# Gathering the first dense block's rows once the slots in use are stored, and turning them right behind the last expert product

### What is the reference?

```python
x = attn_out.transpose(0, 2, 1, 3).reshape(2304, 512)     # tokens after attention
e_idx = argmax(x @ w_gate, axis=1)                        # expert of each token
gate_w = softmax(x @ w_gate)[token, e_idx]                # shapes: N, D, E, F = 2304, 512, 8, 1024
eom = 1.0 / (1.0 + exp(-(x @ w_output_gate)))
for e in range(8):
    h = maximum(x[mask] @ w1[e], 0.0)
    out[mask] = gate_w[mask] * eom[mask, e] * (h @ w2[e])
h = out @ w_in                                            # 512 -> 2048
g = h - tanh(h)
result = g @ w_out                                        # 2048 -> 512
```

### Which lines change?

The gather of block 0 no longer waits for all 25 slots but for those in use. DVE counts the unused slots of either parity in the routing stage and turns the counts into two thresholds (`used_i`); POOL loads them as register values, waits for the stores up to them, and gathers ahead of its two splits of `w_out`. `yg` gets a home behind `y_sb` that nothing else uses. ACT multiplies block 0's rows by their gates, behind its rounding of `w_out`. PE turns them behind the last `down`: it waits that the last `split_x` has left bank `turned0`, and uses the banks `turned1`, `mix`, `turned0`, so that `average` stays with the copy of the last slot. Since the dense buffers now reach down to `y_sb`, ACT's first write of `big` waits for the last even store and PE's first `second` for the last copy. `y_sorted` rows of the seven slots from 18 on are first filled with zeros by seven stores of 256 KB, one in each of the head pairs 2 to 8 of the attention stage, since the gather may run while later slots are unwritten.

```diff
+        used_i = sb("used_i", [P, 2], I32)
+        unused2 = sb("unused2", [P, 2], F32)
...
         y_sb = sb("y_sb", [P, 2, DM], F32)
+        beside_yg = place[0]
+        yg = sb("yg", [P, TT, DM], F32)
         assert place[0] <= 229368
         place[0] = place_of(RING - 1)
-        yg = sb("yg", [P, TT, DM], F32)
...
-        first_turn = [t_ps[1], o_ps[0], o_ps[1]]
+        first_turn = [t_ps[1], o_ps[1], t_ps[0]]
...
+                if 2 <= n < 2 + SLOTS - N // P:
+                    sp.dma_start(ys[(N // P + n - 2) * P:(N // P + n - 1) * P, :], zeros[:, :]).then_inc(zero_out, 16)
...
-            sp.wait_ge(zero_out, 16)
+            sp.wait_ge(zero_out, 16 * (SLOTS - N // P + 1))
...
+            pool.sem_inc(g_lo_ok, 2)
+            used = [pool.value_load(used_i[0:1, r:r + 1], min_val=16, max_val=16 * ((SLOTS + 1 - r) // 2 + 1)) for r in range(2)]
+            for r in range(2):
+                pool.wait_ge(y_out[r], used[r])
+                pool.sem_inc(used_out, 1)
+            gather(0)
             w_out_low(0, 4)
             w_out_low(4, 8)
             pool.wait_ge(xin_ok[(TABLE - 1) % XIN], 16 * ((TABLE - 1) // XIN + 1))
             for r in range(2):
                 pool.wait_ge(y_out[r], 16 * ((SLOTS + 1 - r) // 2 + 1))
-            pool.sem_inc(g_lo_ok, 2)
-            gather(0)
...
+                if t == 0:
+                    act.wait_ge(y_out[0], 16 * ((SLOTS + 1) // 2 + 1))
                 act.activation(big[:, t % 2, :], sq[:, t % 2, :], ACT.Relu, bias=shift[:, 1:2]).then_inc(act_ff, 1)
...
+            for r in range(TT):
+                b, i = TOKENS[r]
+                act.wait_ge(first_in[r], 16)
+                act.activation(yg[:, r, :], yg[:, r, :], ACT.Copy, scale=gate[:, b * QT + i:b * QT + i + 1]).then_inc(gated, 1)
...
+            rs(dve.tensor_reduce(unused2[:, :], unused[:, 0:SLOTS + 1].rearrange("p (k two) -> p two k", two=2), AX.X, ALU.add))
+            dve.tensor_scalar(used_i[:, :], unused2[:, :], -16.0, 16.0 * ((SLOTS + 1) // 2 + 1), ALU.mult, ALU.add)
...
-                dve.wait_ge(gathered if j else first_in[r], 16 * TT * j if j else 16)
+                dve.wait_ge(gathered, 16 * TT * j)
...
-            gate_y(0, 0)
-            gate_y(0, 1)
-            first_yt(0)
-            gate_y(0, 2)
-            first_yt(1)
-            first_yt(2)
+            for r in range(TT):
+                first_yt(r)
...
+                    if t == 0 and r == 0:
+                        pe.wait_ge(y_ok, SLOTS + 1)
...
+            pe.wait_ge(xt_ok, SLOTS + 1)
             for r in range(TT):
                 pe.wait_ge(gated, r + 1)
```

More of the change, by code:

```diff
@@ L202, in build @@
         big = sb("big", [P, 2, TB], F32)
-        assert place[0] <= 229368, place[0]
+        assert place[0] <= beside_yg, place[0]
         def bank(name):
@@ L252, in build @@
         y_out = [sem("y_out0"), sem("y_out1")]
+        used_out = sem("used_out")
         win_ok, wout_ok = sem("win_ok"), sem("wout_ok")
@@ L538, in w_out_low @@
                 pool.tensor_tensor(w_out_lo[:, a:z, :], w_out_sb[:, a:z, :], w_out_hi[:, a:z, :].bitcast(F32), ALU.subtract).then_inc(wo_lo, 1)
[L540 to L544, removed]
             def gather(j):
@@ L554, in _ @@
             pool.sem_inc(g_lo_ok, 2)
+            used = [pool.value_load(used_i[0:1, r:r + 1], min_val=16, max_val=16 * ((SLOTS + 1 - r) // 2 + 1)) for r in range(2)]
+            for r in range(2):
+                pool.wait_ge(y_out[r], used[r])
+                pool.sem_inc(used_out, 1)
             gather(0)
+            w_out_low(0, 4)
+            w_out_low(4, 8)
+            pool.wait_ge(xin_ok[(TABLE - 1) % XIN], 16 * ((TABLE - 1) // XIN + 1))
+            for r in range(2):
+                pool.wait_ge(y_out[r], 16 * ((SLOTS + 1 - r) // 2 + 1))
             for j in range(BLOCKS):
```

### Where does the old version spend its time?

The page is one execution under the profiler, slowest core; times in us unless marked ns, Lnnn a source line. Parts: engine busy times, 40 slices in busy tenths (PEclk is TensorE's granted clock), DMA queues, the critical chain, the costliest instruction groups (busy, mean ns, idle before and its releaser), DMA issues.

```text
span 1047.7 us, 16574 instructions
## 1 busy us (share of the span) xinstructions
PE 977.0 (93%) x5377; PEld 813.5 (78%) x5378; DVE 647.6 (62%) x1242; ACT 501.9 (48%) x1042; POOL 473.3 (45%) x334
## 2 busy tenths in 40 slices
PE   3999989999549999999999969999999999999998
PEld 2667758577438888888888848899999999999997
DVE  3687776877624544444454426777777777777764
ACT  5777776776152120022112026556565565565554
POOL 5565585774589642067337045432232232322221
PEclk9999999999759999999999988999999999999999
DMA  9455565431576342155391111010010020100001
GB/s 207 123 150 138 155 197 140 134 100 33 194 263 253 134 151 100 42 214 184 120 365 47 49 44 38 1 31 31 1 61 1 1 61 1 31 31 1 31 1 31
DMA packets 50000, 101.81 MB, mean 97 GB/s; under 512 B 7312, under 2 KB 16528, under 8 KB 49424
## 3 DMA queue, kind: packets, MB, share of 16 engines
q1 hardware_dynamic: 33408, 54.85, 18.1%
q10 hardware_dynamic: 13616, 36.70, 9.7%
q0 software_dynamic: 2912, 9.44, 2.9%
HBM read 82.62 MB, written 18.35 MB: 96 GB/s over the span
## 4 chain that ended last, share of the span: by engine, by line
PE 76%; DVE 6%; DMA 2%; issue 1%; POOL 1%; ACT 0%; SPq 0%; DVEq 0%; POOLq 0%; ACTq 0%
PE scores L1414 6%; PE scores L1416 6%; PE scores L1415 6%; PE scores L1356 4%; PE average L1369 4%; PE scores L1358 4%; PE average L1371 4%; PE scores L1357 4%; PE average L1370 4%; PE average L1248 2%; PE average L1429 2%; PE mix L1430 2%; PE turned L1429 2%; PE average L1430 2%; PE turned L1430 2%; PE mix L1429 2%
## 5 line engine op out<-in xcount | busy, mean ns | idle before, releaser
L563 POOL TENSOR_TENSOR g_lo<-g,g_hi 128x384 fp32r<-128x384 f32 x96 | 97.7, 1018 | 279.0 <-ACT g_hi L764 278.5
L529 POOL TENSOR_TENSOR ring<-ring 128x2048 fp32r<-128x2048 f32 x30 | 137.2, 4605 | 109.8 <-ACT ring L706 106.0
L706 ACT ACTIVATE ring<-ring 128x2048 fp32r<-128x2048 f32 x30 | 55.7, 1907 | 183.5 <-PE average L1371 81.7
L1414 PE MATMUL scores<-yt_hi,w_in_hi 128*128 128x384 f32 x384 | 131.8, 343 | 1.5 <-DVE yt_lo L1111 1.5
L1416 PE MATMUL scores<-yt_hi,w_in_lo 128*128 128x384 f32 x384 | 130.1, 339 | 0.0
L1415 PE MATMUL scores<-yt_lo,w_in_hi 128*128 128x384 f32 x384 | 129.8, 338 | 0.0
L756 ACT ACTIVATE sq<-scores 128x384 f32<-128x384 f32 x96 | 47.2, 491 | 165.8 <-PE scores L1416 165.8
L1103 DVE COPY_PREDICATED ser<-big,th 128x384 f32<-128x384 int32 x96 | 118.9, 1239 | 3.3
L1098 DVE TENSOR_TENSOR ser<-ser,sq 128x384 f32<-128x384 f32 x96 | 55.9, 582 | 98.0 <-ACT ser L759 98.0
L589 ACT ACTIVATE prob<-scores,nmx 128x128 f32<-128x128 f32 (+3 forms) x128 | 66.3, 524 | 45.8 <-DVE nmx L835 45.4
L1356 PE MATMUL scores<-ring,xt_hi 128*128 x200 | 81.2, 406 | 3.1 <-DVE xt_lo L1047 3.1
(11 more groups left out here) (252 smaller groups left out, 2478.6 us busy)
## 6 DMA issues: line engine op xcount, KB each, us to landing
ring<-in_w ACTq DMA_DIRECT2D x13, 2048.0 KB, 9.1
q_sb<-in_qt SPq DMA_DIRECT2D x48, 288.0 KB, 4.4
k_sb<-in_kt SPq DMA_DIRECT2D x32, 288.0 KB, 4.2
xin<-x_sorted SPq DMA_DIRECT2D x27, 256.0 KB, 2.7
y_sorted<-y_sb SPq DMA_DIRECT2D x25, 256.0 KB, 2.1
v_sb<-in_v SPq DMA_DIRECT2D x16, 256.0 KB, 2.8
ring<-in_w SPq DMA_DIRECT2D x8, 512.0 KB, 4.2
w_out_sb<-in_w_out ACTq DMA_DIRECT2D x1, 4096.0 KB, 15.9
```

Of the source, the lines that this page charges most:

```text
L529: pool.tensor_tensor(ring[:, ring_at(k), 1, part], ring[:, ring_at(k), 1, part].bitcast(F32), ring[:, ring_at(k), 0, part].bitcast(F32), A ...
L563: pool.tensor_tensor(g_lo[:, t % GRING, :], g32[:, t % 2, :], g_hi[:, t % GRING, :].bitcast(F32), ALU.subtract).then_inc(g_lo_ok, 1)
L1414: mm(ff_h(t), w_h, yt_hi[:, j % 2, c, :], start=c == 0, stop=False)
```

### What were the times without the change?

| | us |
|---|---|
| median of three runs | 1049.17 |
| the three runs | 1049.51, 1047.05, 1049.17 |
| the profiled execution, its own time | 1049.49 |
| its span | 1047.7 |
| PE busy | 977.0 (93% of the span) |
| DVE busy | 647.6 (62%) |
| ACT busy | 501.9 (48%) |
| POOL busy | 473.3 (45%) |

### Faster or slower?

Faster: a run takes 1.0% less time than it did.

The changed kernel takes 1037.82 us (median of four runs, 1035.68 to 1038.67), the kernel before 1048.24 beside it: ratio 0.9897, 95% interval 0.9885 to 0.9908, so 9.6 to 12.1 us are gained; the medians lie 10.4 us apart. The forecast was 1039.1, within 1036.0 to 1041.5, and 10.4 us. The profiled execution took 1038.67 us with a span of 1036.8; against the profiled execution of before that is 10.9 us of span.

What follows compares the result with a forecast made beforehand. PE bounds the kernel, but waits in a 13.1 us gap before the dense stage, on the gather behind the last slot's store. Saving 10.05 (gap) + 0.37 (clock) = 10.4 us from 1049.49 gave 1039.1, range 1036.0 to 1041.5.

Steps and rivals of the forecast that it cites:

- The slots in use: Routing: the reference's token counts per expert fill 22 slots of 128 rows; slots 22, 23 and 24 hold no token.
- Rival C: Gather before the dense stage: POOL still waits for slot 24, time within 0.5 us of 1049.5; chance 0.03.
- Part 1: POOL during the expert stage: first gather issued at 588.5, third landed at about 594.3, in POOL's idle time; cost 0.
- Part 2: ACT behind its rounding of `w_out`: three gating copies of 0.60 us, done at 612.5, wanted at 619.8; cost nothing.
- Part 3: Last expert product to first dense product: turning, rounding and subtracting end sooner, start at 622.98 against 633.05; 10.05 us saved.
- Part 4: First dense products: clock falls near 623.50 for 3.40 us, costing 1.70 us instead of 2.07; 0.37 us gained.
- Rival A: Gap before the dense products: the clock stays up, 12.1 us saved, 1037.4 us; chance 0.36.
- Part 5: Dense stage behind the first product: everything moves with it; POOL's next gather and the new waits make nothing late.
- Parts 6 and 7: Routing: two added DVE operations, 0.4 us, hidden; attention: seven stores of zeros, bounds 0 to 20.2 us; both taken as 0.
- The sum: Whole kernel: 10.05 + 0.37 = 10.4 us saved from the profiled 1049.49, giving 1039.1; chance 0.52.

Runs made afterwards that it cites:

- wait_all: The changed kernel, but POOL waits for the stores of all 25 slots before the first gather: 1049.31 us, against 1048.18 for the kernel before.
- the longer gap: The changed kernel with three additional DVE copies between its copy of slot 24 and the first subtraction: 1038.59 us, against 1047.86 for the kernel before.
- the repetition: The changed kernel run once more, unaltered: 1037.39 us, against 1048.18 for the kernel before.
- pad: The kernel before with an unused 64-byte tile in SBUF ahead of the work buffers, shifting them: 1047.92 us in one execution.

### Why was the prediction right, and where it wasn't?

**The slots in use** were 22, as counted: the first gather is issued right behind the store of slot 21 (586.49 + 2.91 = 589.40; forecast 2.89). Rival C is out.

**Part 1, the early gather,** is free, as said: POOL was idle until 606.28. Waiting for all slots (wait_all) brought the whole time back, so this is the part that the gain hangs on.

**Part 2, gating on ACT.** Forecast 0.60 us each, measured 1.93 us for three that overlap, 0.71 for one. It was off by 0.11 us each where there were 7 to spare. What the prediction did not say is its price if it is left out: 5.2 us with the early gather.

**Part 3, the gap.** Forecast 3.04 us from the end of the last product to the first dense one, measured 3.05, in all six profiles with the early gather, the gating on ACT and no copies added. Every step's term held within 0.06 us.

**Part 4, the clock, failed.** I forecast a fall in the gap, which left 0.37 us to gain; the clock stayed at 1.00 and the term was 1.89. (For that case I had given 2.07, half of 4.15 us; the profiles gave 1.89 of it.) Rival A was the right mechanism. Two things were weighed wrongly. First the Trainium skill's rule ("TensorE: Matmul & The Clock Gate", "Part 4: PE-mode transpose"), by which the twelve transposes behind the last product would not hold the clock: with 28 transposes in a row and nothing else the clock stayed up here, so the measurement decides against the rule, at least for these fp32 transposes. Here they held a clock that was already up; whether transposes alone would raise it no run here shows. Second, I took one fall behind 2.50 us of idle time for a measure of how little it takes; the longer gap showed the clock up behind 3.06. The other row, attention's fall after 3.40 us with PE busy for 1.79, was no better a measure: in the gap PE was busy for 1.27 of 3.00 us and the clock stayed.

**Part 5, behind the first product.** Nothing was late. POOL's second gather (624.41) ran well ahead of its readers, and from the first rounding of g on the kernel takes what it took, but for 0.14 us.

**Parts 6 and 7.** DVE's two operations took 0.41 us, and its idle time ahead of the next step shrank from 1.04 to 0.67; in the timeline of DVE:

```profile
287.01 0.18 DVE L1032 TENSOR_REDUCE unused<-small_t 128x2 f32<-128x26 f32 x1
287.22 0.17 DVE L1033 TENSOR_SCALAR used_i<-unused 128x2 int32<-128x2 f32 x1
...
289.29 0.19 DVE L995 TENSOR_REDUCE sum_g<-r_e 128x5 f32<-128x40 f32 x1 [0.67 <-ACT r_b L650]
```

The stores cost 0 within 0.9 us. What the two small tiles do by their place, 0.27 us in the expert stage, had no term in the sum.

**The sum** came out right partly by chance. 10.05 + 0.37 was forecast; by its own terms, with the clock set right, it should have been 10.06 + 1.9 = 12.0, less 0.3 for the addresses, 11.7. The medians show 10.4 and, in the repetition, 10.8 (the recorded ratios 10.8 and 11.6), and both intervals (9.6 to 12.1, 10.1 to 13.2) hold 11.7. Part of the difference is the clock's term: in pad and wait_all the step from the first dense product to the first rounding of g takes 7.77 and 7.76 us rather than 8.15, so it varies from 1.5 to 1.9. Behind the last expert product the profiles agree with the sum: from there to the end of the span the four with the late gather take 427.2 to 427.8 us, the six with the early gather and the gating on ACT, and no copies added, 415.5 to 416.0, so 11.3 to 12.2 less. The rest lies in which execution one starts from. The profiled one, on which the sum rests, took 1049.49 us, 1.3 more than the median of 1048.2, at a mean granted clock of 0.970. In the 23 runs of the kernel before beside the repetition, the five with 0.969 took 1049.5 to 1049.8 and the four with 0.973 took 1047.2 to 1047.3. So the time goes with how much low clock a run has, and in the profiles the short spells that come and go lie in attention. That they make up the whole of the difference isn't shown.

### What carries over to other kernels?

A wait for everything, written because a loop's length is fixed, may be waiting for work that this data doesn't have: compute the threshold where the table is built, and check that the reader's engine has idle time before it. An early transfer pays in full only when the steps behind it leave the gap too: with the gating left on DVE half of the gain was lost (5.2 us of 10.8). Look at short idle stretches of TensorE beside a dense phase by what they do to the granted clock behind them; ten products that nobody reads, in 2.5 us of idle time, gave 1.6 us here.

### What did the runs show of the hardware?

- Twenty-eight fp32 transposes of 128 columns, 3.2 us of nothing else, left the granted clock at 1.00, and twenty of them kept it there as ten products of 512 columns did (1035.34 and 1035.78 us against 1037.39 without).
- The clock fell behind 2.5 us of idle time in all nine profiles without a filler at that place, for 3.4 us each time, and some ten to twelve microseconds later it stayed up behind 1.73 us of idle time (four profiles) and 3.06 us (one profile).
- Moving the work buffers by 64 bytes made 23 slots of products 0.27 us (0.1%) slower, the same to 0.04 us in ten profiles.
